# Gate logits with the gates as the stationary operand, in four column quarters joined by a constant

## The chip, the cores and the metric

One NeuronCore of a Trainium2 chip. The metric is the device time of one execution of the whole program, in microseconds. Its engines are TensorE (PE in the rows; its weight loads are PEld), VectorE (DVE), ScalarE (ACT), GpSimdE (POOL) and SyncE (SP), which issues transfers.

## What is computed

Three layers over 4 x 576 = 2304 tokens of 512 features (8 heads of 64): attention in a window, a dense layer, and a layer of 8 experts of which each token uses one.

```python
# attention: heads 0-3 see the last 32 positions, heads 4-7 every 4th of the last 128
attn = softmax(where(mask, q @ k.T / 8, -1e9)); x = attn @ v
# dense layer
h = x @ w_in; x = (h * tanh(softplus(h))) @ w_out      # 512 -> 2048 -> 512
# experts
logits = x @ w_gate                                    # [2304, 8]
e = argmax(logits); gate_w = softmax(logits)[e]
eom = sigmoid(x @ w_output_gate)[e]
out = gate_w * eom * (relu(x @ w1[e]) @ w2[e])         # 512 -> 1024 -> 512
```

The change touches the two small products `x @ w_gate` and `x @ w_output_gate`, 512 by 16 together.

## The kernel before, in words

All loops are written out by hand, one instruction stream per engine, with semaphores between them. Large products run in float32r split into a high and a low part (three products for one); the attention's value product, the transposes, the gate logits and the ranks run in float32.

The tokens go in six **rounds** `c` of `CHUNK` = 384 tokens. A round has `NF` = 16 **steps** `st`, one for each 128 of the 2048 hidden features. In a step TensorE makes `gemm1` (L400: twelve products of 384 columns, hidden features of this step) and `gemm2` (L415: nine products of 512 columns into the three banks `acc`, for the step two before, `LAG` = 2). Between the two, VectorE clamps (`clamp_h`, L798), ScalarE makes four activations (`gate_q`, L650 to L656), VectorE multiplies and rounds (`make_g`, L804, L809), and GpSimdE subtracts (`subtract_g`, L1078). Beside this the attention of the next round's tokens is made, one group `G` in two steps: in odd steps TensorE turns the probabilities (`turn_probs`, L377) ahead of `gemm1`, and after it multiplies them with the values (`values`, L384, into the bank `misc`; heads 0 and 1 of a group into partitions 0 to 63, heads 2 and 3 into 64 to 127) and makes the next scores (`scores`, L365); VectorE copies, masks and normalises (L776, L757, L770).

The rest of a round belongs to the tokens of the round before (`c - 1`). Its places are a table of steps, read by all engines:

- step 2: ScalarE copies the three finished tiles of 128 tokens to `rows` (`copy_rows`, L665).
- steps 4, 6, 8 (`TURN_AT`): TensorE turns one tile each (`turn_rows`, L426, four transposes into `misc`), ScalarE copies it to `x2T` (`copy_x2T`, L669), which holds features on partitions.
- step 10 (`LOGITS_AT`): TensorE makes the gate logits (`gate_logits`, L433): for each of three tiles four products, with the turned tokens (128 x 128) stationary and 16 columns of gates moving. VectorE reads them out of `misc` and looks for the top expert (`find_top`, L828 to L833); in step 11 follow `choose` on VectorE and `soft` on ScalarE.
- step 12 (`RANKS_AT`): TensorE counts ranks (`ranks`, L440 and L441), VectorE makes gates and positions (`gates_of`, `positions`).
- step 13: GpSimdE scatters the rows to the experts' places in memory (`dispatch`, L1085, three indirect transfers).

`misc` is one bank that these products and the values share; `misc_free` makes TensorE wait for whoever reads it. After the last round the same is done for the last tokens alone, one thing after another (`gate_logits` into `ps_h`), and then the experts run. At the start SP issues all loads of constants (L303 to L305) into one queue, ahead of the loads of the attention's groups 8 and on; the engines wait for the constants once, ahead of round one.

Of the kernel before, what the change touches and what calls it, by code (L numbers as in the profile page):

```python
# [16 lines left out]
D = H * DH  # L17
# [44 lines left out]
TURN_AT = {4: 0, 6: 1, 8: 2}  # L62
LOGITS_AT, RANKS_AT = 10, 12

# [10 lines left out]

def build(nc, pack, masks, eye, tri, small, gates, w_in, w_out, w1, w2, out):
    xs = nc.dram_tensor("dispatched_x", [NE * CAP, ROW], F32).ap()
# [4 lines left out]
    with ctx:  # L82
# [34 lines left out]
        tri_sb = sb("tri_sb", [P, 2, P], F32, phase1)  # L117
        gate_sb = sb("gate_sb", [P, KD, 2 * NE], F32, phase1)
        neg_max = sb("neg_max", [QP, 2, HG], F32, phase1)
# [10 lines left out]
        cnt = sb("cnt", [1, 4, NE], F32, phase1)  # L130
        phase1.close()
        pad_rows = x2T[:, 0:2, :].rearrange("p r n -> p (r n)")[:, 0:ROW]
        cmp18 = u_sb[0:1, :, :].rearrange("p r n -> p (r n)")[:, 0:NE * (N // P)].rearrange("p (e k) -> p e k", e=NE)
# [61 lines left out]
        rows_turned = sem("rows_turned")  # L195
        x2T_ready = sem("x2T_ready")
        logits_full = sem("logits_full")
        logits_read = sem("logits_read")
# [65 lines left out]
        def _(sp):  # L264
# [39 lines left out]
            sp.dma_start(smalls[:, :], small).then_inc(consts_in, 16)  # L304
            sp.dma_start(gate_sb[:, :, :], gates.rearrange("(k p) e -> p k e", p=P)).then_inc(consts_in, 16)  # L305
            for g in range(AHEAD):
                sp.wait_ge(values_done, g + 1)
                load_group(NG + g)
                load_w(NG - 1 + g)
# [45 lines left out]
        def _(pe):  # L355
# [72 lines left out]

            def gate_logits(c, bank, tiles=range(NT)):
                for t in tiles:  # L430
                    pe.wait_ge(x2T_ready, NT * c + t + 1)
                    for k in range(KD):
                        mm = pe.matmul(bank[:, t * 2 * NE:(t + 1) * 2 * NE], x2T[:, k, t * P:(t + 1) * P],  # L433
                                       gate_sb[:, k, :], start=(k == 0), stop=(k == KD - 1))
                if t == NT - 1:
                    mm.then_inc(logits_full, 1)

            def ranks(c, bank):
# [5 lines left out]
            def misc_free(c, st):  # L444

                if c > 0 and st - 1 in TURN_AT or c > 0 and st - 2 in TURN_AT:
                    pe.wait_ge(x2T_ready, NT * (c - 1) + TURN_AT[st - 1 if st % 2 else st - 2] + 1)
                if c > 0 and (st - 1 == LOGITS_AT or st - 2 == LOGITS_AT):
                    pe.wait_ge(logits_read, c)
                if c > 0 and (st - 1 == RANKS_AT or st - 2 == RANKS_AT):  # L450
                    pe.wait_ge(ranks_read, c)

            def round_(c):
                for st in range(NF):
# [12 lines left out]
                    if c > 0 and (st in TURN_AT or st in (LOGITS_AT, RANKS_AT)):  # L467
# [3 lines left out]
                        if st in TURN_AT:  # L471
                            turn_rows(c - 1, TURN_AT[st], misc)
# [10 lines left out]
            for G in range(NG + 1):  # L483
# [6 lines left out]
                if G < NG:  # L490
                    turn_probs(G)
            pe.wait_ge(consts_in, 16 * 3)
            for c in range(NCHUNK):
# [89 lines left out]
        def _(act):  # L583
# [94 lines left out]
            def round_(c):  # L678
                for st in range(NF):
# [14 lines left out]
                    if c > 0 and st in TURN_AT:  # L694
                        copy_x2T(c - 1, TURN_AT[st], misc)
                    if c > 0 and st == LOGITS_AT + 1:
                        soft(c - 1)
# [53 lines left out]
        def _(dve):  # L751
# [128 lines left out]
            def round_(c):  # L880
                for st in range(NF):
# [12 lines left out]
                    else:  # L894
# [7 lines left out]
                    if c > 0 and st == LOGITS_AT + 1:  # L902
                        for part in range(3):
                            choose(c - 1, part)
                    if c > 0 and st == RANKS_AT:
                        gates_of(c - 1, CHOOSE)
                        positions(c - 1, misc, CHOOSE + GATES)
# [22 lines left out]
            normalise(NG)  # L930
            dve.wait_ge(consts_in, 16 * 3)
            dve.wait_ge(mask_in[STRADDLE], 16)
# [4 lines left out]
            make_g(NCHUNK * NF - 1)  # L937
            for t, bank in enumerate(spare_banks):
                dve.wait_ge(rows_turned, NT * last + t + 1)
                nc.vector.tensor_copy(x2T[:, :, t * P:(t + 1) * P], bank[:, :].rearrange("p (k n) -> p k n", k=KD)  # L940
                                      ).then_inc(x2T_ready, 1)
# [113 lines left out]
        def _(pool):  # L1055
# [92 lines left out]

_INS = ['pack', 'masks', 'eye', 'tri', 'small', 'gates', 'w_in', 'w_out', 'w1', 'w2']

# [72 lines left out]
```

## Time and profile before

| | us |
|---|---|
| three runs, median (lowest to highest) | 837.86 (837.82 to 838.02) |
| the profiled execution | 837.12 |
| its span, first to last instruction | 835.3 |
| around the span | 1.8 |
| TensorE busy | 791.2 |
| VectorE busy | 514.8 |
| ScalarE busy | 417.0 |
| GpSimdE busy | 306.0 |

The profile is of one execution. The rounds lie between about 39 and 537 us of the span, the experts after them. A row of a timeline gives start and length in us; lengths overlap, for a matmul is listed from its start to the end of its results, while the next streams already. Starts tell the pace. A line Lnn is a line of the kernel before; the changed kernel has other line numbers.

### The profile page before, as it was taken

To read this page: it belongs to the slowest core of one execution; us is meant where nothing else is said; L and a number is where in the kernel's file an instruction comes from. 1 tells how busy PE (TensorE), PEld (TensorE's weight loads), DVE (VectorE), ACT (ScalarE), POOL (GpSimd) and SP (SyncE) were. 2 spreads that over 40 slices of the span, in tenths; PEclk is the share of its full clock that TensorE was granted. 3 is DMA by queue.
4 is the path that set the end of the run, shared out by engine and by line. 5 is a ranking of instruction groups with operands and counts; after the bars stand their busy time and mean duration, and the time that the engine had idled before them with its cause. 6 is when DMAs were issued, how large, how long until landed. Compare 5 with 4: busy or idle time off the path is not lost.

```text
span 835.3 us, 13721 instructions
## 1 busy us (share of the span) xinstructions
PE 791.2 (95%) x4674; PEld 677.2 (81%) x4675; DVE 514.8 (62%) x1085; ACT 417.0 (50%) x996; POOL 306.0 (37%) x238
## 2 busy tenths in 40 slices
PE   5799999999999999999999999848999999999995
PEld 4688888888888888888888999737888888888883
DVE  5766665557656755576557334367685767767752
ACT  6688867656765676567656554523113113113000
POOL 5578732225331432243333222625325053254100
PEclk9999999999999999999999999959999999999998
DMA  9941111112111211121101200329362635634110
GB/s 331 319 130 35 36 36 36 35 36 73 35 36 36 73 35 36 31 77 36 35 2 40 101 0 1 140 78 336 120 221 96 220 124 183 220 120 157 51 38 25
DMA packets 33492, 78.78 MB, mean 94 GB/s; under 512 B 3776, under 2 KB 4576, under 8 KB 33440
## 3 DMA queue, kind: packets, MB, share of 16 engines
q1 hardware_dynamic: 17952, 36.02, 13.8%
q10 hardware_dynamic: 12368, 31.82, 11.3%
q0 software_dynamic: 3120, 10.26, 3.1%
q8 instruction: 31, 0.51, 0.3%
q14 instruction: 21, 0.17, 0.1%
HBM read 65.71 MB, written 12.37 MB: 93 GB/s over the span
## 4 chain that ended last, share of the span: by engine, by line
PE 88%; ACT 4%; POOL 2%; DVE 2%; issue 2%; DMA 1%; DVEq 0%; ACTq 0%; POOLq 0%
PE acc L415 23%; PE ps_h L400 23%; PE ps_h L525 14%; PE acc L544 14%; PE ps_s L365 3%; PE acc L533 2%; PE misc L384 2%; PE ps_s L377 2%; PE misc L433 2%; PE misc L514 1%; ACT ps_s L632 1%; POOL w_lo L1068 1%; PE misc L426 1%; POOL w_lo L1073 1%; ACT u_sb L654 1%
## 5 line engine op out<-in xcount | busy, mean ns | idle before, releaser
L1078 POOL TENSOR_TENSOR g_lo<-u_sb,g_hi 128x384 fp32r<-128x384 f32 x96 | 97.0, 1011 | 295.1 <-DVE g_hi L809 295.0
L400 PE MATMUL ps_h<-xT_hi,w_hi 128*128 128x384 f32 x384 | 133.5, 348 | 1.3 <-DVE xT_lo L792 1.2
L400 PE MATMUL ps_h<-xT_lo,w_hi 128*128 128x384 f32 x384 | 129.8, 338 | 0.0
L400 PE MATMUL ps_h<-xT_hi,w_lo 128*128 128x384 f32 x384 | 129.7, 338 | 0.0
L650 ACT ACTIVATE u_sb<-u_sb 128x384 f32<-128x384 f32 x96 | 50.3, 524 | 156.7 <-DVE u_sb L798 156.7
L415 PE MATMUL acc<-w_hi,g_hi 128*128 128x512 f32 x288 | 120.5, 418 | 2.0 <-ACT rows L665 1.1
L415 PE MATMUL acc<-w_lo,g_hi 128*128 128x512 f32 x288 | 113.6, 394 | 0.0
L415 PE MATMUL acc<-w_hi,g_lo 128*128 128x512 f32 x288 | 113.3, 393 | 0.0
L798 DVE TENSOR_SCALAR u_sb<-ps_h 128x384 f32<-128x384 f32 x96 | 53.5, 557 | 93.1 <-PE ps_h L400 93.1
L1116 POOL TENSOR_TENSOR w_lo<-stage,w_hi 128x1024 f32 (+1 forms) x32 | 75.7, 2398 | 35.7 <-ACT w_hi L593 26.0
L593 ACT ACTIVATE w_hi<-stage 128x1024 f32 (+1 forms) x32 | 31.6, 1048 | 109.0 <-issue 91.0
L804 DVE SCALAR_TENSOR_TENSOR u_sb<-u_sb,ps_h 128x384 f32<-128x384 f32 x96 | 52.9, 551 | 45.5 <-ACT u_sb L656 44.6
L1122 POOL DMA_INDIRECT out<-y_row,id_out x21 | 20.8, 990 | 153.6 <-DVE y_row L1007 152.6
L400 PEld LDWEIGHTS ps_h<-xT_hi,w_hi 128*128 128x128 f32 x384 | 72.6, 189 | 3.9 <-issue 1.5
L400 PEld LDWEIGHTS ps_h<-xT_lo,w_hi 128*128 128x128 f32 x384 | 72.6, 189 | 2.3
L400 PEld LDWEIGHTS ps_h<-xT_hi,w_lo 128*128 128x128 f32 x384 | 72.4, 189 | 0.0
L544 PE MATMUL acc<-w_hi,heT_hi 128*128 128x512 f32 x168 | 68.1, 405 | 1.9 <-DVE heT_lo L999 1.9
L415 PEld LDWEIGHTS acc<-w_hi,g_hi 128*128 128x128 f32 x288 | 54.5, 189 | 14.7 <-issue 2.3
L544 PE MATMUL acc<-w_hi,heT_lo 128*128 128x512 f32 x168 | 66.3, 394 | 0.0
L544 PE MATMUL acc<-w_lo,heT_hi 128*128 128x512 f32 x168 | 66.2, 394 | 0.0
L415 PEld LDWEIGHTS acc<-w_hi,g_lo 128*128 128x128 f32 x288 | 54.5, 189 | 12.5
L600 ACT ACTIVATE w_hi<-stage_w 128x1024 f32 (+1 forms) x32 | 31.3, 1048 | 60.3 <-PE acc L544 54.1
(171 smaller groups left out, 1637.0 us busy)
## 6 DMA issues: line engine op xcount, KB each, us to landing
stage<-in_w ACTq DMA_DIRECT2D x32, 512.0 KB, 5.5
stage<-in_pack SPq DMA_DIRECT2D x43, 352.0 KB, 3.0
stage_w<-in_w ACTq DMA_DIRECT2D x28, 512.0 KB, 4.2
x_row<-dispatched_x SPq DMA_DIRECT2D x22, 258.0 KB, 2.7
w_loaded<-in_w_in SPq DMA_DIRECT2D x8, 512.0 KB, 7.5
w_loaded<-in_w_out SPq DMA_DIRECT2D x8, 512.0 KB, 7.3
dispatched_x<-x2T SPq DMA_DIRECT2D x8, 258.0 KB, 6.0
stage_w<-in_w SPq DMA_DIRECT2D x4, 512.0 KB, 5.4
```

The costliest lines, as they stand in the source:

```text
L365: mm = pe.matmul(ps_s[0:QP, odd, pair * P:(pair + 1) * P], q[d, pair * QP:(pair + 1) * QP], k[d, K_OFF + pair * P:K_OFF + (pair + 1) * P], ...
L400: mm = pe.matmul(ps_h[f % 2][:, 0:CHUNK], w[:, o:o + P], x[:, c % 2, k, :], start=(k == 0 and w is w_hi and x is xT_hi), stop=(k == KD - 1 ...
L415: mm = pe.matmul(acc[t][:, :], g[:, n % RING, t * P:(t + 1) * P], w[:, o:o + D], start=(f == 0 and g is g_hi and w is w_hi), stop=(f == NF ...
L525: mm = pe.matmul(ps_h[half][:, :], x[:, k * P:(k + 1) * P], w[:, o:o + 512], start=(k == 0 and x is xe_hi and w is w_hi), stop=(k == KD - ...
L544: mm = pe.matmul(acc[0][:, :], x[:, k * P:(k + 1) * P], w[:, o:o + 512], start=(k == 0 and x is heT_hi and w is w_hi), stop=(k == FE // P ...
L593: nc.scalar.activation(w_hi[:, bass.ds((e % 2) * SET * PIECE + q * PIECE, PIECE)], stage[:, q, :], ACT.Copy).then_inc(w_hi_done, 1)
L600: nc.scalar.activation(w_hi[:, bass.ds((e % 2) * SET * PIECE + (KD + q) * PIECE, PIECE)], stage_w2[:, q, :], ACT.Copy).then_inc(w_hi_done, 1)
L650: nc.scalar.activation(u, u, ACT.Exp).then_inc(u_ready, 1)
L798: nc.vector.tensor_scalar(u_sb[:, n % RING, :], ps_h[n % 2][:, 0:CHUNK], H_MAX, None, ALU.min).then_inc(h_clamped, 1)
L804: nc.vector.scalar_tensor_tensor(out=u, in0=u, scalar=1.0, in1=ps_h[n % 2][:, 0:CHUNK], op0=ALU.subtract, op1=ALU.mult, reverse0=True).the ...
L1078: nc.gpsimd.tensor_tensor(g_lo[:, n % RING, :], u_sb[:, n % RING, :], g_hi[:, n % RING, :].bitcast(F32), ALU.subtract).then_inc(g_lo_done, 1)
L1116: nc.gpsimd.tensor_tensor(w_lo[:, at], stage[:, q, :], w_hi[:, at].bitcast(F32), ALU.subtract).then_inc(w1_lo, 1)
```

## The change

In rounds two to six the gate logits are made the other way round. `gate_parts` (step 10) keeps the gates stationary, padded from 16 to 32 columns (`GE`): for each of the four 128s of the features one product of 384 moving columns, each into its own 32 partitions of `misc` with tile position (0, 32k), none added to another. VectorE copies the 128 x 384 result to `partsT`, which lies in the first quarter of `x2T` (`copy_parts`, step 10). `join_parts` (step 12) makes the logits from it, tokens on partitions again: three products with 128 of its columns stationary and the constant `sel` moving, a 16-column identity four times over, which adds the four quarters. The steps behind move by two: `find_top` to 12, `choose` and `soft` to 13, ranks to 14, the dispatch to 15. The last round has steps of its own: tiles are turned in steps 3, 4, 5, quarters in 6, join in 7, ranks in 9, dispatch in 10. The logits of the last tokens, after the rounds, stay as they were. `sel` is one more small load on SP, behind the gates'.

```diff
-LOGITS_AT, RANKS_AT = 10, 12
+LOGITS_AT, JOIN_AT, RANKS_AT = 10, 12, 14
+LAST_TURN_AT = {3: 0, 4: 1, 5: 2}
+LAST_LOGITS_AT, LAST_JOIN_AT, LAST_RANKS_AT = 6, 7, 9
+GE = 32
...
+        partsT = x2T[:, 0, :]
...
+            sp.dma_start(sel_sb[:, :], sel).then_inc(consts_in, 16)
...
+            def gate_parts(c, bank):
+
+                pe.wait_ge(x2T_ready, NT * (c + 1))
+                for k in range(KD):
+                    mm = pe.matmul(bank[k * GE:(k + 1) * GE, 0:CHUNK], gate_sb[:, k, :], x2T[:, k, :],
+                                   start=True, stop=True, skip_group_check=True)
+                mm.then_inc(parts_full, 1)
+
+            def join_parts(c, bank):
+                pe.wait_ge(parts_copied, c + 1)
+                for t in range(NT):
+                    mm = pe.matmul(bank[:, t * 2 * NE:(t + 1) * 2 * NE], partsT[:, t * P:(t + 1) * P], sel_sb[:, :],
+                                   start=True, stop=True)
+                mm.then_inc(logits_full, 1)
...
-                        elif st == LOGITS_AT:
-                            gate_logits(c - 1, misc)
+                        elif st == logits_at:
+                            gate_parts(c - 1, misc)
+                        elif st == join_at:
+                            join_parts(c - 1, misc)
...
             def copy_x2T(c, t, bank):
+                if c > 0:
+                    act.wait_ge(logits_full, c)
...
+            def copy_parts(c, bank):
+                dve.wait_ge(parts_full, c + 1)
+                nc.vector.tensor_copy(partsT, bank[:, 0:CHUNK]).then_inc(parts_copied, 1)
...
-                    if c > 0 and st == LOGITS_AT:
+                    if c > 0 and st == steps_of(c)[1]:
+                        copy_parts(c - 1, misc)
+                    if c > 0 and st == steps_of(c)[2]:
                         find_top(c - 1, misc)
...
-                    if c > 0 and st == RANKS_AT + 1:
+                    if c > 0 and st == steps_of(c)[3] + 1:
                         dispatch(c - 1)
...
+    a['sel'] = np.tile(np.eye(GE, 2 * NE, dtype=np.float32), (P // GE, 1))
```

How this moves instructions, at two places. TensorE in step 10 of round three, before: the end of `gemm1`, the twelve gate products, the start of `gemm2`.

```order
L400 MATMUL ps_h<-xT_hi,w_hi 128x384
L400 MATMUL ps_h<-xT_lo,w_hi 128x384
L400 MATMUL ps_h<-xT_hi,w_lo 128x384
L433 MATMUL misc<-gate_sb,x2T 128x16 x12
L415 MATMUL acc<-w_hi,g_hi 128x512
L415 MATMUL acc<-w_lo,g_hi 128x512
```

The same step of the change (`gemm1` is its L414, `gemm2` its L429), and two steps later the join:

```order
L414 MATMUL ps_h<-xT_hi,w_lo 128x384
L456 MATMUL misc<-x2T,gate_sb 32x384 x4
L429 MATMUL acc<-w_hi,g_hi 128x512
...
L414 MATMUL ps_h<-xT_hi,w_lo 128x384
L463 MATMUL misc<-sel_sb,x2T 128x16 x3
L429 MATMUL acc<-w_hi,g_hi 128x512
```

Twelve products of 16 columns became four of 384 columns on 32 partitions each, and three of 16 columns in a later step.

VectorE from the normalising of step 10 to the copy that opens step 11, in round two, before: the logits are copied from `misc` (L828) and searched.

```order
L770 TENSOR_TENSOR probs<-ps_s,rsum 96x512
L828 COPY logits<-misc 128x48
L831 TENSOR_REDUCE r<-logits 128x3
L832 TENSOR_TENSOR rt<-logits,r 128x24
L833 TENSOR_TENSOR rt<-rt,smalls 128x24
L776 COPY probsT<-ps_s 128x384
```

The same place in the change (L812 is the normalising, L818 the copy of the turned probabilities), and the next even step:

```order
L812 TENSOR_TENSOR probs<-ps_s,rsum 96x512
L869 COPY x2T<-misc 128x384
L818 COPY probsT<-ps_s 128x384
...
L812 TENSOR_TENSOR probs<-ps_s,rsum 96x512
L874 COPY logits<-misc 128x48
L877 TENSOR_REDUCE r<-logits 128x3
L878 TENSOR_TENSOR rt<-logits,r 128x24
L879 TENSOR_TENSOR rt<-rt,smalls 128x24
L818 COPY probsT<-ps_s 128x384
```

In step 10 one copy of 128 x 384 stands where the logits' copy and search stood; these stand in step 12.

## Rows read from the trace of the kernel before

**Rows 1.** The page: TensorE's busy time, and the chain that ended last by engine.
```profile
PE 791.2 (95%) x4674; PEld 677.2 (81%) x4675; DVE 514.8 (62%) x1085; ACT 417.0 (50%) x996; POOL 306.0 (37%) x238
...
PE 88%; ACT 4%; POOL 2%; DVE 2%; issue 2%; DMA 1%; DVEq 0%; ACTq 0%; POOLq 0%
```

**Rows 2.** Waits of TensorE, 45 to 533 us: us in total, times, longest us.
```profile
PE ps_s L377 <- DVE probs L770: 1.5, 1, 1.5
PE acc L415 <- ACT rows L665: 1.1, 4, 0.3
```

**Rows 3.** Timeline of TensorE, round three: start us, length us, line, operation, count.
```profile
259.40 0.34 PE L400 MATMUL ps_h<-xT_lo,w_hi 128*128 128x384 f32 x1
259.57 0.33 PE L400 MATMUL ps_h<-xT_hi,w_lo 128*128 128x384 f32 x1
259.74 2.75 PE L433 MATMUL misc<-gate_sb,x2T 128*128 128x16 f32 x24
262.34 0.48 PE L415 MATMUL acc<-w_hi,g_hi 128*128 128x512 f32 x1
```

**Rows 4.** Timeline of TensorE at the same place of round two.
```profile
172.84 2.81 PE L433 MATMUL misc<-gate_sb,x2T 128*128 128x16 f32 x24
175.49 0.78 PE L415 MATMUL acc<-w_hi,g_hi 128*128 128x512 f32 x1
```

**Rows 5.** Stretch of 3.4 us: busy PE, PEld, DVE, ACT, POOL, granted clock.
```profile
175.40:178.80 3.40, 3.40 (x10) 2.73 (x10) 0.75 (x4) 0.52 (x1) 0.00 (x0) 0.50 0.00 0
```

**Rows 6.** Timeline of TensorE at the ranks, rounds two and three.
```profile
187.15 0.29 PE L440 MATMUL misc<-onehot,tri_sb 128*128 128x24 f32 x2
...
272.46 0.30 PE L440 MATMUL misc<-onehot,tri_sb 128*128 128x24 f32 x2
...
272.82 0.48 PE L415 MATMUL acc<-w_hi,g_hi 128*128 128x512 f32 x1
```

**Rows 7.** Timeline of TensorE, windows under 0.1 us: attention's values, what runs then.
```profile
167.16 0.34 PE L400 MATMUL ps_h<-xT_hi,w_lo 128*128 128x384 f32 x1
167.42 0.30 PE L384 MATMUL misc<-probsT,stage 128*64 128x96 f32 x1
...
167.42 0.31 PE L384 MATMUL misc<-probsT,stage 128*64 128x96 f32 x2
...
167.64 0.34 PE L384 MATMUL misc<-probsT,stage 128*64 128x96 f32 x4
...
167.72 0.26 PE L384 MATMUL misc<-probsT,stage 128*64 128x96 f32 x2
167.91 0.30 PE L365 MATMUL ps_s<-qk_hi 64*96 64x128 f32 x2
```

**Rows 8.** Timeline of VectorE after the logits; in brackets, idle time before.
```profile
175.69 0.21 DVE L828 COPY logits<-misc 128x48 f32<-128x48 f32 x1 [1.29 <-PE misc L433]
...
179.77 0.56 DVE L776 COPY probsT<-ps_s 128x384 f32<-128x384 f32 x1 [3.23 <-PE ps_s L377]
```

**Rows 9.** Timelines of GpSimdE and ScalarE; the page's transfers (count, us to landing).
```profile
195.90 1.10 POOL L1085 DMA_INDIRECT dispatched_x<-rows,pos_i  x1 [0.30 <-issue]
...
217.43 1.54 ACT L665 ACTIVATE rows<-acc 128x512 f32<-128x512 f32 x3
...
dispatched_x<-rows,pos_i POOLq DMA_INDIRECT x18, 3.1
```

**Rows 10.** Timelines of ScalarE and TensorE in the last round, steps 4 and 5.
```profile
482.70 0.58 ACT L669 ACTIVATE x2T<-misc 128x512 f32<-128x512 f32 x1
...
484.32 0.40 PE L415 MATMUL acc<-w_hi,g_hi 128*128 128x512 f32 x1
```

**Rows 11.** Timelines of SP's issues and of ScalarE at the start.
```profile
14.51 0.63 SPq L305 DMA_DIRECT2D gate_sb<-in_gates  x1
15.18 2.50 SPq L270 DMA_DIRECT2D stage<-in_pack  x1
...
27.13 0.57 ACT L626 ACTIVATE qk_hi<-stage 128x448 fp32r<-128x448 f32 x1
```

More of the change, by code:

```diff
@@ L62, with steps_of @@
 TURN_AT = {4: 0, 6: 1, 8: 2}
-LOGITS_AT, RANKS_AT = 10, 12
+LOGITS_AT, JOIN_AT, RANKS_AT = 10, 12, 14
+LAST_TURN_AT = {3: 0, 4: 1, 5: 2}
+LAST_LOGITS_AT, LAST_JOIN_AT, LAST_RANKS_AT = 6, 7, 9
+GE = 32
+def steps_of(c):
+    if c == NCHUNK - 1:
+        return LAST_TURN_AT, LAST_LOGITS_AT, LAST_JOIN_AT, LAST_RANKS_AT
+    return TURN_AT, LOGITS_AT, JOIN_AT, RANKS_AT
 FIRST, STRADDLE, INNER = range(3)
@@ L73, in mask_of, with build @@
     return FIRST if (kind, g) in ((0, 0), (1, 2)) else INNER
-def build(nc, pack, masks, eye, tri, small, gates, w_in, w_out, w1, w2, out):
+def build(nc, pack, masks, eye, tri, small, gates, sel, w_in, w_out, w1, w2, out):
     xs = nc.dram_tensor("dispatched_x", [NE * CAP, ROW], F32).ap()
@@ L117, in build @@
         tri_sb = sb("tri_sb", [P, 2, P], F32, phase1)
-        gate_sb = sb("gate_sb", [P, KD, 2 * NE], F32, phase1)
+        gate_sb = sb("gate_sb", [P, KD, GE], F32, phase1)
+        sel_sb = sb("sel_sb", [P, 2 * NE], F32, phase1)
         neg_max = sb("neg_max", [QP, 2, HG], F32, phase1)
@@ L196, in build @@
         x2T_ready = sem("x2T_ready")
+        parts_full = sem("parts_full")
+        parts_copied = sem("parts_copied")
         logits_full = sem("logits_full")
@@ L427, in turn_rows, with gate_logits @@
                 mm.then_inc(rows_turned, 1)
-            def gate_logits(c, bank, tiles=range(NT)):
+            def gate_logits(c, bank, tiles):
                 for t in tiles:
@@ L433, in gate_logits @@
                         mm = pe.matmul(bank[:, t * 2 * NE:(t + 1) * 2 * NE], x2T[:, k, t * P:(t + 1) * P],
-                                       gate_sb[:, k, :], start=(k == 0), stop=(k == KD - 1))
+                                       gate_sb[:, k, 0:2 * NE], start=(k == 0), stop=(k == KD - 1))
                 if t == NT - 1:
                     mm.then_inc(logits_full, 1)
+            def gate_parts(c, bank):
[10 more added lines that the diff above has]
+                mm.then_inc(logits_full, 1)
             def ranks(c, bank):
@@ L444, in misc_free @@
             def misc_free(c, st):
-                if c > 0 and st - 1 in TURN_AT or c > 0 and st - 2 in TURN_AT:
-                    pe.wait_ge(x2T_ready, NT * (c - 1) + TURN_AT[st - 1 if st % 2 else st - 2] + 1)
-                if c > 0 and (st - 1 == LOGITS_AT or st - 2 == LOGITS_AT):
+                if c == 0:
+                    return
+                turn_at, logits_at, join_at, ranks_at = steps_of(c)
+                before_it = [x for x in (*turn_at, logits_at, join_at, ranks_at) if x < st]
+                if not before_it:
+                    return
+                if before_it[-1] in turn_at:
+                    pe.wait_ge(x2T_ready, NT * (c - 1) + turn_at[before_it[-1]] + 1)
+                elif before_it[-1] == logits_at:
+                    pe.wait_ge(parts_copied, c)
+                elif before_it[-1] == join_at:
                     pe.wait_ge(logits_read, c)
-                if c > 0 and (st - 1 == RANKS_AT or st - 2 == RANKS_AT):
+                else:
                     pe.wait_ge(ranks_read, c)
             def round_(c):
+                turn_at, logits_at, join_at, ranks_at = steps_of(c)
                 for st in range(NF):
@@ L466, in round_ @@
                             scores(G + 1)
-                    if c > 0 and (st in TURN_AT or st in (LOGITS_AT, RANKS_AT)):
+                    if c > 0 and (st in turn_at or st in (logits_at, join_at, ranks_at)):
                         misc_free(c, st)
@@ L470, in round_ @@
                             pe.wait_ge(xlo_done, G)
-                        if st in TURN_AT:
-                            turn_rows(c - 1, TURN_AT[st], misc)
-                        elif st == LOGITS_AT:
-                            gate_logits(c - 1, misc)
+                        if st in turn_at:
+                            turn_rows(c - 1, turn_at[st], misc)
+                        elif st == logits_at:
+                            gate_parts(c - 1, misc)
+                        elif st == join_at:
+                            join_parts(c - 1, misc)
                         else:
@@ L491, in _ @@
                     turn_probs(G)
-            pe.wait_ge(consts_in, 16 * 3)
+            pe.wait_ge(consts_in, 16 * 4)
             for c in range(NCHUNK):
@@ L693, in round_ @@
                             split_qk(G + 2)
-                    if c > 0 and st in TURN_AT:
-                        copy_x2T(c - 1, TURN_AT[st], misc)
-                    if c > 0 and st == LOGITS_AT + 1:
+                    if c > 0 and st in steps_of(c)[0]:
+                        copy_x2T(c - 1, steps_of(c)[0][st], misc)
+                    if c > 0 and st == steps_of(c)[2] + 1:
                         soft(c - 1)
@@ L899, in round_ @@
                             normalise(G)
-                    if c > 0 and st == LOGITS_AT:
+                    if c > 0 and st == steps_of(c)[1]:
+                        copy_parts(c - 1, misc)
+                    if c > 0 and st == steps_of(c)[2]:
                         find_top(c - 1, misc)
-                    if c > 0 and st == LOGITS_AT + 1:
+                    if c > 0 and st == steps_of(c)[2] + 1:
                         for part in range(3):
                             choose(c - 1, part)
-                    if c > 0 and st == RANKS_AT:
+                    if c > 0 and st == steps_of(c)[3]:
                         gates_of(c - 1, CHOOSE)
@@ L930, in _ @@
             normalise(NG)
-            dve.wait_ge(consts_in, 16 * 3)
+            dve.wait_ge(consts_in, 16 * 4)
             dve.wait_ge(mask_in[STRADDLE], 16)
@@ L938, in _ @@
             for t, bank in enumerate(spare_banks):
+                dve.wait_ge(logits_full, last)
                 dve.wait_ge(rows_turned, NT * last + t + 1)
@@ L1146, in _ @@
                 expert_tiles(e, False)
-_INS = ['pack', 'masks', 'eye', 'tri', 'small', 'gates', 'w_in', 'w_out', 'w1', 'w2']
+_INS = ['pack', 'masks', 'eye', 'tri', 'small', 'gates', 'sel', 'w_in', 'w_out', 'w1', 'w2']
 def _layouts(np, q, k, v):
@@ L1211 @@
     a['masks'], a['eye'], a['tri'], a['small'] = _constants(np)
-    a['gates'] = np.concatenate([inputs['moe2_w_gate'], inputs['moe2_w_output_gate']], axis=1)
+    a['gates'] = np.concatenate([inputs['moe2_w_gate'], inputs['moe2_w_output_gate'], np.zeros((D, GE - 2 * NE), np.float32)], axis=1)
+    a['sel'] = np.tile(np.eye(GE, 2 * NE, dtype=np.float32), (P // GE, 1))
     a['w_in'], a['w_out'] = inputs['moe_w_in'], inputs['moe_w_out']
```

## The prediction, made before the changed kernel ran

> **What bounds the kernel now.** I read the page first: TensorE is busy for 95% of the span, and the chain of work that ended last lies on it for 88% [rows 1]. The second view is who waited for whom on TensorE between 45 and 533 us, nearly the whole of the six rounds: one wait of 1.5 us and four of 0.3 us at most [rows 2]. So in the rounds TensorE hardly waits for the engines beside it, and a microsecond of TensorE's own work that goes is a microsecond of the kernel; work of VectorE, ScalarE or GpSimdE counts only where it makes TensorE wait.
>
> The third view is the timeline of TensorE where the change cuts, in round three (the gate logits of a round's tokens are made one round later, so in rounds two to six). The last 384-column matmul of the first product starts at 259.57, the gate logits at 259.74, the second product at 262.34 [rows 3]. A 384-column row is followed by the next after 0.17 us when nothing stands between (259.40 to 259.57). The gate logits thus cost 262.34 - 259.57 - 0.17 = 2.60 us. The 12 products are 24 rows in the trace: each float32 product has two loads of stationary data and two streams. With 16 columns streamed behind a load of 128, the loads set the pace.
>
> The fourth view is the same place in round two, the first with gate logits. There the second product's first matmul takes 0.78 us where it takes 0.48 in rows 3 [rows 4], and the granted clock from 175.4 to 178.8 is 0.50, that is 1.2 GHz in place of 2.4 [rows 5]. What TensorE did just before the fall were these 24 short rows. From the first gate-logit matmul to the ranks two steps later it is 187.15 - 172.84 = 14.31 us there and 272.46 - 259.74 = 12.72 us in round three [rows 3, 4, 6]: this fall cost 1.59 us.
>
> **The change, part by part.**
>
> *Removed*: five times 2.60 us of TensorE, 13.0 us.
>
> *Added, the join*: three products of 16 columns, six rows of the old kind. The ranks are four such rows (24 columns, also behind loads of 128): from 272.46 to 272.82, 0.36 us [rows 6]. 24 rows cost 2.60 and 4 rows 0.36, so one more costs (2.60 - 0.36) / 20 = 0.11, and six cost 0.36 + 2 x 0.11 = 0.58 us.
>
> *Added, the quarters*: four products of 384 columns, eight rows, each with 32 stationary columns. The nearest thing in the trace is the attention's product with the values: four float32 products of 96 columns with 64 stationary columns, two into partitions 0 to 63 and two into 64 to 127, also eight rows. They start in pairs: the first two together last 0.31 us where one lasts 0.30, so the second starts 0.01 later; the last two start at 167.72, the two before at 167.64, so a pair follows a pair after 0.08 us [rows 7]. I read a pair as the two halves of the columns side by side, each streaming 96 columns in 0.08 us; 384 columns take four times that, 0.32. The lower bound is all four quarters side by side, the upper bound one after the other; I take the lower, since rows 7 show the engine doing it with two, although the program has both products of the first half ahead of those of the second. From the first start to the last it is then 0.32 for the second row of a quarter and 3 x 0.01 for the offsets, 0.35, and the last row streams for 0.32. To this come the changes of shape: from full columns to halves the first row came 0.26 us after the last 384-column row, 0.09 more than 0.17, and after the last start of a pair (167.73) the next product came at 167.91, 0.18 later, 0.10 more than the 0.08 of streaming [rows 7]. So the quarters cost 0.09 + 0.35 + 0.32 + 0.10 = 0.86 us.
>
> The page "TensorE: Matmul & The Clock Gate" of the Trainium skill (Part 3, "Measured speedup vs the span model") gives 2.38 times for three column tiles, not 3. By it, as an estimate, the eight rows would stream for 8 x 0.32 / (4 x 0.79) = 0.81 us in place of 0.64, 0.9 us more over the kernel; by the rows nothing is lost.
>
> *Per round* 0.86 + 0.58 = 1.44 us in place of 2.60: 1.16 saved, 5.8 in five rounds.
>
> *The fall of the clock* came after the longest run of short rows in the rounds. The longest that is left has six rows. I count the 1.59 us as gained; the bounds are 0 and 1.59.
>
> *VectorE* gets one copy of 128 x 384 from PSUM per round. The same shape takes 0.56 us [rows 8]. It stands in step 10 after the normalising; there VectorE waited 1.29 us for the logits and, after its work on them, 3.23 us for the next step [rows 8], and that idle time hides it: nothing. Without that cover the next step's values product, which takes the same bank, would wait up to 0.56 us, 2.8 in all. The search for the top expert and what follows it move two steps with their distances kept.
>
> *The dispatch* moves from step 13 to step 15 of GpSimdE. Rows are overwritten in step 2 of the next round, where the copy begins at 217.43; the last of the three scatters was issued at 195.90 and one lands in 3.1 us [rows 9]. Two steps are 12.72 - 2.60 = 10.1 us, so 21.5 - 10.1 = 11.4 us stay: nothing. Behind the dispatch on GpSimdE stand the same subtractions as before, now in the next round's first step.
>
> *The last round's own steps*: turning a tile in every step wants ScalarE's copy out of the one bank before the next step. In the trace that copy ends at 482.70 + 0.58 = 483.28, and the next first product is through at 484.32 [rows 10]: 1.0 us to spare, so nothing; and nothing gained, since the rows' next use is after that round.
>
> *SP* issues one DMA more, at the price of the gates' own: 0.63 us. The load behind it was issued at 15.18 over 2.5 us, and its data is first read at 27.13 [rows 11]: hidden; if not, 0.6 us.
>
> **Sum.** 837.12 us (the profiled execution) - 5.8 - 1.6 = 829.7. The runs' median stands 0.74 above that execution, so I say 830.5.
>
> **The rivals.**
>
> *Strict order* (chance 0.09). As a mechanism here: a quarter's second row waits 0.32 for its first, and only then can the next quarter start, side by side with it. The starts are 0, 0.32, 0.33, 0.65, 0.66, 0.98, 0.99, 1.31; the cost with the join is 0.09 + 1.31 + 0.32 + 0.10 + 0.58 = 2.40 us per round, 0.20 saved, 1.0 in all, and with the clock 2.6: 835.3 us. Against it are the pairs in rows 7: in that order the first four rows would lie in one half, 0.08 apart each. The page "TensorE: Matmul & The Clock Gate" of the Trainium skill (Part 3, "What overlaps and what doesn't") says that matmuls start and end in program order, which would be this rival; as I read rows 7, the trace does not agree.
>
> *Two side by side only* (0.08), the most that the trace shows: 3 x 0.32 + 0.01 to the last start, then 0.32 + 0.10, with 0.09 ahead 1.48; with the join 2.06, saved 0.54 x 5 = 2.7, with the clock 4.3: 833.6 us.
>
> *Quarters one after the other* (0.07), the case that ends slower. Place: the four products in the step of the logits. 7 x 0.32 + 0.32 + 0.10 + 0.09 = 2.75, with the join 3.33, 0.73 more per round, 3.7 in all; less the clock's 1.6 this is 839.9 us, and without it 841.5. For it: four different operands are streamed at once, where rows 7 show two. It decides from the point at which the quarters cost more than 2.60 - 0.58 = 2.02 us (2.3 with the clock's gain).
>
> *The clock falls as often as before* (0.14), here or elsewhere: all as forecast but the 1.59, 832.1 us.
>
> *A wait not seen* (0.05): between 833 and 839.
>
> **How the numbers follow.** The forecast has 0.57. The range goes from 829.0 (the shape changes cost nothing, 0.19 x 5 = 0.95, and half a microsecond between runs) to 835.0, which takes in the forecast, the clock's case and two side by side, 0.79 together, and a little of the last. What a measurement here can tell from no change is 0.2%, 1.7 us. Faster by more: 0.57 + 0.14 + 0.08, most of strict order (835.3 is 0.3% below) and some of the unseen: 0.87. Slower: the serial case, 0.07. Same: 0.06.
>
> **What would show it.** Right: four rows of 32 columns that start within 0.05 us, four more about 0.32 later, the second product 0.86 + 0.17 = 1.03 us after the last 384-column row in place of 2.77; six rows for the join at 0.58; the granted clock at full in all five rounds; no new wait on TensorE. Wrong: starts 0.32 us apart one by one; a wait of TensorE before the values in the step after the quarters, before the join, or at the turns of the last round; a stretch at 1.2 GHz after the join.

## The result, and the profile after

The changed kernel took 831.33 us in the median of 6 runs (830.3 to 833.53), the kernel before 837.92 us in 6 runs (three of them those of the table ahead): ratio 0.9924, 95% interval 0.9907 to 0.9942. The forecast was 830.5 us, between 829.0 and 835.0. The profiled execution took 831.16 us with a span of 829.4, against 837.12 and 835.3.

The page of the changed kernel: TensorE's busy time and the chain by engine, to set beside [rows 1].

```profile
PE 785.6 (95%) x4624; PEld 667.5 (80%) x4625; DVE 516.8 (62%) x1090; ACT 416.9 (50%) x996; POOL 305.9 (37%) x238
...
PE 88%; ACT 4%; POOL 2%; DVE 2%; issue 2%; DMA 1%; DVEq 0%; ACTq 0%; POOLq 0%
```

The waits of TensorE in the changed kernel from 45 to 526 us (by reason: us in all, how often, the longest): the same two as in [rows 2], so no wait came in.

```profile
PE ps_s L391 <- DVE probs L812: 1.5, 1, 1.5
PE acc L429 <- ACT rows L705: 1.1, 4, 0.3
```

The timeline of TensorE in round three, at the quarters and at the join, which answers to [rows 3]. The row with x4 is from a window of 0.01 us at 257.49.

```profile
257.21 0.33 PE L414 MATMUL ps_h<-xT_hi,w_lo 128*128 128x384 f32 x1
257.47 0.53 PE L456 MATMUL misc<-x2T,gate_sb 128*32 128x384 f32 x4
...
257.47 0.85 PE L456 MATMUL misc<-x2T,gate_sb 128*32 128x384 f32 x8
258.25 0.51 PE L429 MATMUL acc<-w_hi,g_hi 128*128 128x512 f32 x1
258.59 0.40 PE L429 MATMUL acc<-w_lo,g_hi 128*128 128x512 f32 x1
...
268.24 0.33 PE L414 MATMUL ps_h<-xT_hi,w_lo 128*128 128x384 f32 x1
268.41 0.74 PE L463 MATMUL misc<-sel_sb,x2T 128*128 128x16 f32 x6
268.99 0.48 PE L429 MATMUL acc<-w_hi,g_hi 128*128 128x512 f32 x1
269.31 0.40 PE L429 MATMUL acc<-w_lo,g_hi 128*128 128x512 f32 x1
```

Four rows run at 257.49, all of which began at 257.47 or within 0.03 of it; a window at 257.80 still has four, one at 257.85 all eight. From the last 384-column row to the second product it is 258.25 - 257.21 = 1.04 us, where it was 2.77; the join's place takes 268.99 - 268.24 = 0.75, that is 0.58 more than 0.17.

Stretches of the changed kernel: busy PE, PEld, DVE, ACT, POOL, then the granted clock; the first is the place of [rows 4, 5], the second lies behind the rounds.

```profile
171.40:178.80 7.40, 7.40 (x46) 5.84 (x46) 3.41 (x9) 3.77 (x11) 2.80 (x3) 1.00 0.01 2
534.80:555.10 20.30, 7.26 (x24) 6.02 (x25) 13.42 (x39) 4.21 (x6) 6.49 (x5) 0.50 0.19 58
```

The fall of the clock in round two is gone. Behind the rounds, where TensorE is partly idle, this execution ran 20.3 us or more at 0.50; the kernel before ran 16.9 there, and so did a second profile of the changed kernel (its run "again" below):

```profile
544.10:561.00 16.90, 5.56 (x17) 4.42 (x18) 11.73 (x29) 3.97 (x5) 5.73 (x4) 0.50 0.23 77
...
537.70:554.60 16.90, 6.10 (x18) 4.86 (x19) 11.63 (x28) 3.84 (x5) 5.72 (x4) 0.50 0.24 78
```

The timeline of ScalarE gives the length of the rounds: in step 2 it begins to copy the rows that the round before has finished, and the last such copy stands behind the last round. First the kernel before (its copy at 217.43 is in [rows 9]), then the changed kernel.

```profile
130.53 0.57 ACT L665 ACTIVATE rows<-acc 128x512 f32<-128x512 f32 x1
302.73 0.57 ACT L665 ACTIVATE rows<-acc 128x512 f32<-128x512 f32 x1
536.11 0.60 ACT L665 ACTIVATE rows<-acc 128x512 f32<-128x512 f32 x1 [0.27 <-PE acc L415]
...
130.76 0.57 ACT L705 ACTIVATE rows<-acc 128x512 f32<-128x512 f32 x1
215.05 0.57 ACT L705 ACTIVATE rows<-acc 128x512 f32<-128x512 f32 x1
299.36 0.57 ACT L705 ACTIVATE rows<-acc 128x512 f32<-128x512 f32 x1
529.64 0.60 ACT L705 ACTIVATE rows<-acc 128x512 f32<-128x512 f32 x1 [0.28 <-PE acc L429]
```

From the copy of round three to that of round four it is 85.30 us before and 84.31 after: 1.0 less. From the copy of round two to that of round three, where the clock fell, it is 86.90 and 84.29: 2.6 less, so 1.6 for the fall. From the first copy to the last it is 405.58 and 398.88: the rounds are 6.7 us shorter.

VectorE's copy of the quarters in step 10 of round two, beside [rows 8]: 0.54 us, and 1.57 us of idle time are left behind it.

```profile
174.54 0.54 DVE L869 COPY x2T<-misc 128x384 f32<-128x384 f32 x1
176.66 0.56 DVE L818 COPY probsT<-ps_s 128x384 f32<-128x384 f32 x1 [1.57 <-PE ps_s L391]
```

### The profile page after: what moved, and what is told of

It is laid out like the page before. It is cut to its first block, busy times and chain, and to the rows that moved or that the text cites. A ratio compares the mean times of both kernels' runs of the same rounds, so it can differ in the third digit from the quotient of the medians.

```text
span 829.4 us, 13647 instructions
## 1 busy us (share of the span) xinstructions
PE 785.6 (95%) x4624; PEld 667.5 (80%) x4625; DVE 516.8 (62%) x1090; ACT 416.9 (50%) x996; POOL 305.9 (37%) x238
## 3 DMA queue, kind: packets, MB, share of 16 engines
q10 hardware_dynamic: 12368, 31.82, 11.4%
## 4 chain that ended last, share of the span: by engine, by line
PE 88%; ACT 4%; POOL 2%; DVE 2%; issue 2%; DMA 1%; DVEq 0%; ACTq 0%; POOLq 0%
PE acc L429 23%; PE ps_h L414 23%; PE ps_h L565 14%; PE acc L584 14%; PE ps_s L379 3%; PE acc L573 2%; PE misc L398 2%; PE ps_s L391 2%; PE misc L554 1%; ACT ps_s L672 1%; POOL w_lo L1117 1%; PE misc L440 1%; POOL w_lo L1122 1%; ACT u_sb L694 1%; PE misc L456 0%
## 5 line engine op out<-in xcount | busy, mean ns | idle before, releaser
L414 PE MATMUL ps_h<-xT_hi,w_hi 128*128 128x384 f32 x384 | 133.6, 348 | 1.2 <-DVE xT_lo L834 1.2
L414 PE MATMUL ps_h<-xT_lo,w_hi 128*128 128x384 f32 x384 | 129.9, 338 | 0.0
L414 PE MATMUL ps_h<-xT_hi,w_lo 128*128 128x384 f32 x384 | 129.9, 338 | 0.0
L429 PE MATMUL acc<-w_hi,g_hi 128*128 128x512 f32 x288 | 120.3, 418 | 2.0 <-ACT rows L705 1.1
L429 PE MATMUL acc<-w_lo,g_hi 128*128 128x512 f32 x288 | 113.0, 392 | 0.0
L429 PE MATMUL acc<-w_hi,g_lo 128*128 128x512 f32 x288 | 112.9, 392 | 0.0
L414 PEld LDWEIGHTS ps_h<-xT_hi,w_hi 128*128 128x128 f32 x384 | 72.6, 189 | 3.9 <-issue 1.5
L414 PEld LDWEIGHTS ps_h<-xT_lo,w_hi 128*128 128x128 f32 x384 | 72.8, 189 | 2.2
L414 PEld LDWEIGHTS ps_h<-xT_hi,w_lo 128*128 128x128 f32 x384 | 72.6, 189 | 0.0
L429 PEld LDWEIGHTS acc<-w_hi,g_hi 128*128 128x128 f32 x288 | 54.1, 188 | 17.8 <-issue 4.8
L429 PEld LDWEIGHTS acc<-w_hi,g_lo 128*128 128x128 f32 x288 | 54.1, 188 | 12.3
```

Source lines behind the costliest of these rows:

```text
L414: mm = pe.matmul(ps_h[f % 2][:, 0:CHUNK], w[:, o:o + P], x[:, c % 2, k, :], start=(k == 0 and w is w_hi and x is xT_hi), stop=(k == KD - 1 ...
L429: mm = pe.matmul(acc[t][:, :], g[:, n % RING, t * P:(t + 1) * P], w[:, o:o + D], start=(f == 0 and g is g_hi and w is w_hi), stop=(f == NF ...
```

## The experiments

My theory had two parts: TensorE's own work shrinks because the four quarters stream side by side, and the clock no longer falls in round two. Eight different kernels were tried in ten runs.

**The kernel before, again.** No edit.

> The kernel before once more, unchanged. If the fall of TensorE's clock in the rounds belongs to the runs of 24 short rows, this profile shows one or more stretches at 0.50 directly behind gate logits, each costing 1.6 us, and the time is 837.9 us. If it was a chance of the one profile, no stretch at 0.50 lies between 45 and 533 us and the time is still 837.9 us (or 836.3 us).

837.86 us (10 runs), ratio 0.9996 (0.9983 to 1.0009). The fall is there again, at the same place behind the first gate logits:

```profile
175.20:178.50 3.30, 3.30 (x9) 2.58 (x9) 0.75 (x4) 0.34 (x1) 0.00 (x0) 0.50 0.00 0
```

So it is no chance of one profile. Neither profile has one behind the other four runs of 24 short rows.

**One column group.** All four products add up in partitions 0 to 31; `sel` has one identity with zeros below, so the join keeps its shape.

```diff
-                    mm = pe.matmul(bank[k * GE:(k + 1) * GE, 0:CHUNK], gate_sb[:, k, :], x2T[:, k, :],
-                                   start=True, stop=True, skip_group_check=True)
+                    mm = pe.matmul(bank[0:GE, 0:CHUNK], gate_sb[:, k, :], x2T[:, k, :],
+                                   start=(k == 0), stop=(k == KD - 1))
...
-                nc.vector.tensor_copy(partsT, bank[:, 0:CHUNK]).then_inc(parts_copied, 1)
+                nc.vector.tensor_copy(partsT[0:GE, :], bank[0:GE, 0:CHUNK]).then_inc(parts_copied, 1)
```

> The changed kernel with its four gate products adding up in one column group (partitions 0 to 31) in place of four; join and copies keep their shapes. If the gain comes from four quarters side by side, the eight rows now start about 0.33 us apart, the place takes 7 x 0.33 in place of 0.37 us from first to last start, 1.92 us more in each of five rounds, and the time is 831.3 + 9.6 = 840.9 us, slower than the kernel before. If it comes from the longer rows alone, whatever column group they lie in, the starts and the time stay at 831 to 832 us.

842.86 us, ratio to the kernel before 1.0051 (1.0037 to 1.0065): slower than before, the side that the rival of one after the other had. Its timeline in round three:

```profile
259.32 0.33 PE L414 MATMUL ps_h<-xT_hi,w_lo 128*128 128x384 f32 x1
259.58 2.77 PE L456 MATMUL misc<-x2T,gate_sb 128*32 128x384 f32 x8
262.28 0.50 PE L429 MATMUL acc<-w_hi,g_hi 128*128 128x512 f32 x1
```

2.96 us from row to row in place of 1.04: 1.92 more, as expected. The time came 2 us above the expected 840.9; the rounds alone, 408.42 us from first to last copy, are 9.5 longer than the changed kernel's, for 9.6. The same eight rows with the same shapes, in one group instead of four, cost more than the old logits did. One thing else differs: here the products add up in the bank. They do so in the next kernel as well, which is 1.28 us shorter at this place, so it is the groups that count.

**Two column groups**, the products alternating between them.

```diff
+                    mm = pe.matmul(bank[k % 2 * GE:(k % 2 + 1) * GE, 0:CHUNK], gate_sb[:, k, :], x2T[:, k, :],
+                                   start=(k < 2), stop=(k >= 2), skip_group_check=True)
```

> The changed kernel with its four gate products in two column groups of 32, two products adding up in each. Side by side: pairs of rows 0.33 us apart, 3 x 0.33 from first to last start, 0.62 us more per round, 831.3 + 3.1 = 834.4 us. In strict program order over two groups (the program alternates between them) the starts would be 0, 0.33, 0.33, 0.66, 0.66 and so on, 1.3 from first to last, 0.95 us more per round and 836.1 us. If column groups do not matter: 831 to 832 us.

834.15 us, ratio 0.996 (0.9941 to 0.998). Its timeline in round three:

```profile
257.86 0.33 PE L414 MATMUL ps_h<-xT_hi,w_lo 128*128 128x384 f32 x1
258.12 1.48 PE L456 MATMUL misc<-x2T,gate_sb 128*32 128x384 f32 x8
259.54 0.50 PE L429 MATMUL acc<-w_hi,g_hi 128*128 128x512 f32 x1
```

1.68 us, 0.64 more than with four groups, where strict order asked for 0.95 more. With one, two and four groups the place costs 2.96, 1.68 and 1.04 us: each doubling of the groups takes away half of the streaming. Its rounds take 402.04 us, 3.2 more than with four groups.

**The old products, split over two steps.** The changed kernel's step table with the old form of product: tiles 0 and 1 in step 10, tile 2 in step 12.

```diff
+                for t in range(2):
+                    for k in range(KD):
+                        mm = pe.matmul(bank[:, t * 2 * NE:(t + 1) * 2 * NE], x2T[:, k, t * P:(t + 1) * P],
+                                       gate_sb[:, k, 0:2 * NE], start=(k == 0), stop=(k == KD - 1))
...
+                t = NT - 1
+                for k in range(KD):
```

> The changed kernel with the old gate products (turned tokens stationary): two tiles, 16 rows, in step 10, the third, 8 rows, in step 12, so the same 24 short rows as before but no run of 24. Theory of the clock: no fall behind them; their work costs what it did, with one return to the large products more per round (0.09 us), so 837.9 + 0.45 - 1.6 = 836.7 us, and 1.00 granted in all rounds. Rival, the fall has nothing to do with the length of the run: 838.3 us and a stretch at 0.50 behind gate logits in some round.

838.27 us, ratio 0.9991 (0.9976 to 1.0006). The time is the rival's, the clock in the rounds is the theory's:

```profile
171.40:178.80 7.40, 7.40 (x49) 6.97 (x48) 3.05 (x8) 3.90 (x12) 2.14 (x2) 1.00 0.01 2
539.90:563.60 23.70, 10.64 (x32) 8.71 (x33) 13.43 (x39) 4.21 (x6) 6.57 (x5) 0.50 0.22 73
```

No fall in round two, but 23.7 us at half clock behind the rounds where the kernel before has 16.9. This profile is of its slowest run (839.35 us). The timeline of its ScalarE, the copies of rounds three and four:

```profile
216.19 0.57 ACT L707 ACTIVATE rows<-acc 128x512 f32<-128x512 f32 x1
301.49 0.58 ACT L707 ACTIVATE rows<-acc 128x512 f32<-128x512 f32 x1
```

85.30 us, as in the kernel before: the same 24 rows in two places cost no more than in one (I had expected 0.09), and moving the steps by two gains nothing by itself. From the first copy to the last it takes 403.94 us, 1.6 less than before, so in the rounds the fall's 1.6 us are gained. The median of ten runs does not show them. Whether the fall comes in every run of the kernel before, or the gain is lost behind the rounds, the runs without a profile do not tell; and one profile without a fall does not show that the length of a run of short rows decides.

**The changed kernel again**, on the chip of the next three.

> The changed kernel once more, to stand beside the next three on one chip. 831.3 us again; the same starts of rows; the granted clock at full in the rounds. If the gain of the clock is kept, its mean granted clock lies above that of the kernel before (0.984); if it is given back behind the rounds, the mean is the same and runs of equal mean clock differ by 5 x 1.01 = 5.1 us, the work alone.

831.25 us, ratio 0.993 (0.9908 to 0.9952). The clock is at 1.00 in the rounds. The mean granted clock of its five runs is 0.985, of the fourteen of the kernel before beside it 0.984: the gain was kept in part. A third time, in more runs:

> The changed kernel a third time, in five rounds, only to stand beside the next one: 831.3 us.

833.03 us, ratio 0.9935 (0.9915 to 0.9955), 1.7 us above the expected 831.3; here the mean clock was 0.983 on both sides. Runs of equal mean granted clock can be set side by side. Medians in us, with the number of runs, over all comparisons:

| mean granted clock | before | changed | transposed join in step 11 |
|---|---|---|---|
| 0.987 | 835.97 (7) | 830.30 (5) | 828.79 (4) |
| 0.985 | 836.98 (23) | 831.25 (4) | none |
| 0.983 | 838.00 (20) | 833.28 (7) | 831.44 (5) |

At equal mean clock the change is worth 5.7, 5.7 and 4.7 us, and both kernels have runs at all three clocks. The rounds of its three profiles agree: 398.88, 398.86 and 398.85 us from first to last copy.

**No steps of its own for the last round.**

```diff
 def steps_of(c):
-    if c == NCHUNK - 1:
-        return LAST_TURN_AT, LAST_LOGITS_AT, LAST_JOIN_AT, LAST_RANKS_AT
     return TURN_AT, LOGITS_AT, JOIN_AT, RANKS_AT
```

> The changed kernel without the last round's own steps: its tiles turned in steps 4, 6, 8, quarters in 10, join in 12, ranks in 14, dispatch in 15, as in the other rounds. My theory: nothing is gained by them in the rounds, 831.3 us; but the dispatch of step 15 now lies close to the end of the rounds, and GpSimdE's last two subtractions wait behind its three scatters (some 3.9 us), as does TensorE's last second product, so 1 to 4 us slower is the most it can cost: 832 to 835 us. Rival: no difference, 831.3 us, and the wait of TensorE for the last subtraction stays at 0.9 us.

840.22 us, ratio 1.0027 (1.0011 to 1.0043): 9 us slower than the changed kernel, more than either theory gave it. The transfer in its chain behind the rounds, with the time in it:

```profile
526.71 7.53 DMA dispatched_x<-rows,pos_i
```

The timeline of its ScalarE, where the copy of the last rows waits for that transfer:

```profile
534.32 1.57 ACT L703 ACTIVATE rows<-acc 128x512 f32<-128x512 f32 x3 [4.95 <-DMA dispatched_x<-rows,pos_i]
```

The waits of its TensorE there:

```profile
PE misc L438 <- ACT rows L703: 4.0, 1, 4.0
PE acc L427 <- POOL g_lo L1125: 1.0, 1, 1.0
```

The stretch at half clock behind it (busy PE, PEld, DVE, ACT, POOL, granted clock):

```profile
533.20:563.80 30.60, 15.50 (x57) 13.45 (x58) 15.50 (x42) 6.73 (x10) 8.17 (x6) 0.50 0.17 51
```

The subtractions that I suspected cost nothing new (1.0 us, as 0.9 before). It is `rows`: the last tokens' rows may be written only when the scatter of the round before has landed, and issued in step 15 it landed 7.5 us later. TensorE waited 4.0 us, and the 30.6 us at half clock behind it took more.

**The join by transposes**: three transposes in place of three products (one row each in place of two), and VectorE adds the quarters as it reads.

```diff
-                    mm = pe.matmul(bank[:, t * 2 * NE:(t + 1) * 2 * NE], partsT[:, t * P:(t + 1) * P], sel_sb[:, :],
-                                   start=True, stop=True)
+                    mm = pe.transpose(bank[:, t * P:(t + 1) * P], partsT[:, t * P:(t + 1) * P], ident[:, :])
...
+                    nc.vector.tensor_reduce(logits[:, :, :],
+                                            bank[:, 0:CHUNK].rearrange("p (t k e) -> p t e k", t=NT, k=KD)[:, :, 0:2 * NE, :],
+                                            AX.X, ALU.add).then_inc(logits_read, 1)
```

> The changed kernel with the join done by three transposes, one row each, and the four quarters added by one reduction on VectorE as it reads them out. Three rows of 0.11 us less per round, 1.7 us in all: 829.7 us if TensorE's rows are what counts. Rival: the longer read on VectorE delays its step and nothing is gained, 831.3 us.

830.8 us, ratio 0.9928 (0.9904 to 0.9952), not to be told from the changed kernel. The timeline of its TensorE in round three, at the join:

```profile
268.19 0.34 PE L414 MATMUL ps_h<-xT_hi,w_lo 128*128 128x384 f32 x1
268.37 0.49 PE L463 MATMUL misc<-ident,x2T 128*128 128x128 f32 x3
268.61 0.48 PE L429 MATMUL acc<-w_hi,g_hi 128*128 128x512 f32 x1
268.93 0.40 PE L429 MATMUL acc<-w_lo,g_hi 128*128 128x512 f32 x1
```

The wait of its TensorE in the rounds for the copied rows:

```profile
PE acc L429 <- ACT rows L704: 1.5, 5, 0.5
```

The place takes 0.42 us in place of 0.75: the rows went as expected, and the round takes 83.97 us, 0.34 less. From the first copy to the last only 0.8 of the expected 1.7 us came (398.05 us). The new wait of 0.5 us for the copied rows stands at the start of the last round, and the step with it takes 0.7 us longer than in the changed kernel (4.89 for 4.19 us between the starts of its first products). There ScalarE issues four loads of weights. The timelines of its issues in the kernel before, the changed kernel and this one:

```profile
460.66 1.81 ACTq L607 DMA_DIRECT2D stage<-in_w  x4
...
455.26 3.22 ACTq L647 DMA_DIRECT2D stage<-in_w  x4
...
454.20 4.58 ACTq L646 DMA_DIRECT2D stage<-in_w  x4
```

In the kernel before the last scatter was issued 9 us ahead of these loads; here the scatters of step 15 are issued beside them, the issue takes 4.58 us, ScalarE's next activations start only at 458.83, and the copy of the rows behind them, at 464.79, is what TensorE waits for. The last scatter, issued at 455.20, had landed after 7.4 us.

**The transposed join in step 11**, behind the turned probabilities; search in 11, ranks in 12, dispatch in 13.

```diff
-LOGITS_AT, JOIN_AT, RANKS_AT = 10, 12, 14
+LOGITS_AT, JOIN_AT, RANKS_AT = 10, 11, 12
...
                         turn_probs(G)
+                    if c > 0 and st == join_at:
+                        join_parts(c - 1, misc)
                     gemm1(c, st)
```

> As the one before, with the join moved to the odd step 11, directly behind the turned probabilities and ahead of the first product; the search moves to step 11, the ranks back to 12. Each return from float32 rows to the large products costs 0.09 us in the first row behind; here the join has none of its own, so 0.09 x 5 = 0.45 us less than the one before: 829.2 us, and the first row behind the join has the 0.26 us that it has behind the turned probabilities anyway. Rival: the return is not what those 0.09 us are, and the join's place does not matter; or TensorE waits for the copy of the quarters, which has only 0.8 us to spare, and it is slower.

> The kernel with the transposed join in step 11 again, in more runs. By its rows it does 5 x 0.40 = 2.0 us less work on TensorE than the changed kernel (0.33 for three rows, about 0.07 to 0.09 for the return), so 829.3 us, and 1.5 to 2.0 us below the changed kernel at equal mean clock. Rival: the two medians lie within 0.5 us, since what the rows save the clock takes back.

830.78 and 830.48 us, where 829.2 and 829.3 were expected; ratios 0.9925 (0.9903 to 0.9948) and 0.9912 (0.9891 to 0.9934). In the second comparison the changed kernel beside it had 833.03; at equal mean clock it is 1.5 and 1.8 us below the changed kernel (table above). It is the fastest of all, by little. The timeline of its TensorE in step 11 of round three:

```profile
260.07 0.49 PE L391 MATMUL ps_s<-ident,probs 96*128 96x96 f32 x4
260.40 0.49 PE L463 MATMUL misc<-ident,x2T 128*128 128x128 f32 x3
260.65 0.42 PE L414 MATMUL ps_h<-xT_hi,w_hi 128*128 128x384 f32 x1
260.91 0.34 PE L414 MATMUL ps_h<-xT_lo,w_hi 128*128 128x384 f32 x1
```

The join takes 0.25 us here, and the first large row behind it 0.26 (260.65 to 260.91). The round takes 83.87 us, 0.10 less than with the same join in step 12, as expected; that it is the return that is saved is not shown, for the ranks moved too. Its scatters are issued two steps earlier again, the four loads take 1.81 us to issue, and the 0.5 us wait is gone.

The rounds of one profile of each kernel, from ScalarE's copies, in us:

| kernel | round three to four | first to last copy |
|---|---|---|
| before | 85.30 | 405.58 |
| one column group | 86.20 | 408.42 |
| two column groups | 84.93 | 402.04 |
| old products, split | 85.30 | 403.94 |
| changed | 84.31 | 398.88 |
| no steps of its own for the last round | 84.30 | 403.55 |
| join by transposes | 83.97 | 398.05 |
| transposed join in step 11 | 83.87 | 397.16 |

## Why the prediction was right, and where it was off

**What bounds it**: right. The work left TensorE and the time followed; no wait came in, and the rounds are 6.7 us shorter, where the sum had 5.8 + 1.6 = 7.4.

**The quarters**: right, 1.04 - 0.17 = 0.87 us for 0.86. Four quarters stream side by side, with one and two groups as controls. The strict order of the page "TensorE: Matmul & The Clock Gate" of the Trainium skill (Part 3, "What overlaps and what doesn't") does not hold here: the program has the four quarters one behind the other, two rows each, and four rows start within 0.03 us. The trace does not name the product of a row; that no two of the four are of one quarter is read from the kernel with one group, whose eight rows take 2.77 us in place of 0.85. In [rows 7], too, rows of the second half start beside the first ones of the first half, whose products both stand ahead of them. Nor does its 2.38 times for three tiles show (same part, "Measured speedup vs the span model"): from one group to four the place loses 1.92 us, which is six rows of 0.32; nothing is lost to packing.

**The join**: 0.58 for 0.58, but *per round* 1.16 us was too much; 1.0 came. The step that was mis-sized is the end of each place. I had counted each place up to the first large row, and that row is followed late, where the next ones take 0.23 to 0.24 us: by 0.08 behind the old logits (262.34 to 262.65), by 0.11 behind the quarters (258.25 to 258.59), by 0.09 behind the join (268.99 to 269.31). So it should have been (2.60 + 0.08) - (0.87 + 0.11) - (0.58 + 0.09) = 1.03 us. It is no price of a second place: the split kernel has two places for one, and the same round as before.

**The clock**: its place and its 1.59 us were right in the rounds, where 1.6 us came. Both profiles of the kernel before have the fall, and none of the ten profiles of the other kernels has one in the rounds. That the length of the run of short rows decides stays an argument: four of the five runs of 24 rows had no fall in either profile. "The longest that is left has six rows" counts rows of 16 and 24 columns alone; eight rows of 96 columns and twelve of 128 follow each other in 1.14 us in every odd step that makes attention, in both kernels, and no fall came directly behind them.

What a run keeps of it is another matter. Behind the rounds the stretch at 0.50 was at least 20.3 us, 16.9 us, and 20.3 us with another 3.3 later, in the three profiles of the changed kernel with spans of 829.4, 828.5 and 831.5 us; it differs from execution to execution of one kernel, and that the fall in the rounds moved there is not shown. The mean granted clock of all runs is 0.9837 before (63 runs) and 0.9845 after (17), and one stretch of 3.4 us at 0.50 makes 3.4 x 0.5 / 835 = 0.002. So only a part of this term shows in the mean; where the rest goes is open. The medians moved by 6.6, 6.7 and 5.0 us in the three comparisons, where the sum had 7.4.

**VectorE and SP**: hidden, as said. The 3.23 us of idle time that were to hide the copy were read where the clock had fallen; in round three they are 1.72 in the kernel before, still enough. The issue of `sel` took 2.50 us, not 0.63, and the load behind it went out at 17.61 in place of 15.18; the first round began at 39.13 us (39.25 before).

**The dispatch**: the answer (nothing) was right, the 11.4 us of slack were not. I had read them at rounds two and three. Before the last round the first expert's weights are loaded, and the scatters land late there, while the copy of the rows begins early, for the last round's steps are short. The DMA issues of the changed kernel from 453 to 465 us (count, KB each, median us to landing):

```profile
stage<-in_w ACTq DMA_DIRECT2D x4, 512.0 KB, 7.3
dispatched_x<-rows,pos_i POOLq DMA_INDIRECT x3, 6.6
```

The last of the three scatters in the timeline of GpSimd, changed kernel:

```profile
456.26 0.96 POOL L1134 DMA_INDIRECT dispatched_x<-rows,pos_i  x1 [0.30 <-issue]
```

And in that of ScalarE, the copy that overwrites the rows, by which all three must have landed:

```profile
464.74 1.55 ACT L705 ACTIVATE rows<-acc 128x512 f32<-128x512 f32 x3
```

6.6 us is the median of the three; at that, 456.26 + 6.6 = 462.9, and 1.9 us were left. The last of them alone took 6.9, which leaves 1.6. What I did not see is the other side: beside scatters ScalarE's issue of the loads takes longer, 2.4 to 4.6 us in the profiles that scatter in step 15 for 1.8 to 1.9 in those that scatter in step 13, and in the kernel with transposes TensorE lost 0.7 us by it.

**The last round's own steps**: "nothing, and nothing gained" holds against the kernel before, whose dispatch stood in step 13. Against the same kernel without them they are worth 9 us: they are what lets the other rounds dispatch in step 15. The reason that I gave, that the rows' next use is after that round, overlooked that this use comes directly behind it, and that a scatter issued so late takes 7.5 us.

**The rivals**: strict order, two side by side and one after the other are each shown to be otherwise by rows; made on purpose, the last two came out at 834.15 and 842.86 us, where I had 833.6 and 839.9.

## What to carry to other kernels

Where a product has few columns on one side, keep that side stationary in column groups and stream the long side: the same eight rows cost 2.96, 1.68 and 1.04 us in one, two and four groups. Count a place up to where the large rows have their pace again, not up to the first of them: here 0.08 to 0.11 us lay behind it, and leaving them out made a saving of 1.0 us look like 1.16. Compare whole rounds between two fixed events: three profiles of one kernel agreed there to 0.03 us, while the spans differed by 3. A step that is moved later must be checked in every round, most of all the last, where the scatters landed in 6.6 to 7.5 us in place of 3.1 and the next user came sooner.

## What I had not expected

A scatter of one tile lands in 3.1 us in the median of the whole kernel [rows 9], but in 6.6 us while four 512 KB loads run beside it, and in 7.5 us at the end of the rounds; and those loads take up to 4.58 us to issue in place of 1.81. TensorE starts rows of other column groups ahead of rows that stand before them in the program: four rows, read as one of each quarter, start within 0.03 us, and the other four come behind them. And the stretch at 1.2 GHz behind the rounds, in work that no edit touched, differs by some 3 us or more between executions of one kernel, so that a gain of 1.6 us that is plain in the rounds does not show in the median of ten runs of the split kernel.
